# Gate rows of an mLSTM attention: sequence-wide scans against rows of a chunk and head

## What was changed

The max scan still runs over the sequence on 40 partitions, in three scans with nothing between them. Six matmuls with 0/1 matrices (`moves`) then bring its result, by chunk, into one PSUM tile of 96 rows (chunk and head) by 129 columns, the first being the scan's value before the chunk. All other gate operations are done once on these 96 rows by 128 columns, with the gates loaded a second time in that layout (`fic`). The results go to three tiles `AB` of 32 rows each of decays, their remainders, sources and theirs; a chunk is picked from a tile by the scale `slots`, which has a 1 for the rows of that chunk and head. On TensorE three warm-ups replace seven, and the products of steps 0 and 1 come ahead of the first log weights and those of step 2 right behind log weights 1. The clearing of the two `kq` buffers changes engines, and some loads change their order. The functions `pattern`, `select`, `scores`, `in_chunk` and all behind the attention stay.

```diff
-WARM_UP = 7
+WARM_UP = 3
...
-GATE_PARTS = [(0, 2 * CH), (2 * CH, 4 * CH), (4 * CH, S)]
-PART_OF = [0, 0, 1, 1, 2, 2]
+SCAN_PARTS = 3
+ROWS_G = NCC * H
+SLOTS = 4
...
-    g_f, g_i = g_fi[:, 0], g_fi[:, 1]
-    g_m, g_A = [at(f"g_{n}", R_H + 26624 + 3072 * j, [GR, S]) for j, n in enumerate("mA")]
-    g_ah = at("g_ah", R_H + 20480 + 3072 * 4, [GR, S], F32R)
-    g_bh = at("g_bh", R_X1 + 6144, [GR, S], F32R)
-    g_reset = at("g_reset", R_X1 + 3072, [GR, S])
-    g_ea = at("g_ea", R_X1 + 9216, [GR, S])
+    g_mx = at("g_mx", R_H + 26624, [GR, 1 + S])
+    fic = at("fic", R_H + 29760, [ROWS_G, 2, CH])
+    c_f, c_i = fic[:, 0], fic[:, 1]
+    c_A = at("c_A", R_H + 30784, [ROWS_G, CH])
+    c_ah = at("c_ah", R_H + 31296, [ROWS_G, CH], F32R)
+    c_bh = at("c_bh", R_H + 31808, [ROWS_G, CH], F32R)
+    c_one = at("c_one", R_H + 32320, [ROWS_G, CH])
+    c_ea = at("c_ea", R_H + 32832, [ROWS_G, CH])
+    moves = at("moves", R_H + 33344, [GR, 224])
...
-    AB = [at("AB0", R_X1, [P, S], F32R), at("AB1", o + 47296, [P, S], F32R)]
+    AB = [at(f"AB{n}", o + 47296 + 512 * n, [P, CH], F32R) for n in range(3)]
+    slots = at("slots", o + 48832, [P, SLOTS, 6])
...
+    M_BANK = S_BANK[0:ROWS_G, 0:1 + CH]
+    G_SCAN, G_DECAY, G_SOURCE, G_SOURCE_HI, G_SOURCE_LO, G_DECAY_LO = SCAN_PARTS, 8, 10, 11, 12, 13
+
+    def place(cc):
+
+        b, c = cc // NC, cc % NC
+        return (b, c) if c < SLOTS else (2, 2 * b + c - SLOTS)
+
+    def hi_count(group):
+        return (2, 7, 5)[group]
+
+    def lo_count(group):
+        return (0, 4, 2)[group]
...
     def p_bank(n):
-        return BANK[n % 2 if n < NG // 2 else 0]
+        return BANK[6 if n == 2 else n % 2 if n < NG // 2 else 0]
...
-            sp.dma_start(g_fi[:, :, 0:2 * CH], a["fi"][:, :, 0:2 * CH]).then_inc(ld_gates, 16)
-            sp.dma_start(g_fi[:, :, 2 * CH:S], a["fi"][:, :, 2 * CH:S]).then_inc(ld_gates2, 16)
+            sp.dma_start(g_fi[:, :, :], a["fi"]).then_inc(ld_gates, 16)
+            sp.dma_start(fic[:, :, :], a["fic"]).then_inc(ld_chunks, 16)
...
             load_qk(0)
             load_kv(0)
-            load_o(0)
             load_qk(1)
             load_kv(1)
+            load_o(0)
+            sp.dma_start(sel_raw[:, :, :].rearrange("p g m -> p (g m)"), a["sel"]).then_inc(ld_sel, 16)
             load_scaled(1)
             load_o(1)
+            sp.dma_start(turned_rows[:, :], a["turned"]).then_inc(ld_rows, 16)
             load_piece(sp, 0)
...
+            pe.wait_ge(ld_moves, 16)
+            for c in range(NC):
+                pe.wait_ge(gate_step, c // 2 + 1)
+                first = 24 - 8 * c if c < SLOTS else 120 + 8 - 8 * (c - SLOTS)
+                mm = pe.matmul(M_BANK, moves[:, first:first + ROWS_G], g_mx[:, c * CH:(c + 1) * CH + 1],
+                               start=(c == 0), stop=(c == NC - 1))
+            mm.then_inc(moved, 1)
+            for n in range(2):
+                products(n)
             pe.wait_ge(const_ready, 2)
             for n in range(2):
                 log_weights(n)
-                products(n)
+            products(2)
...
+            def decays_hi(group):
+
+                act.wait_ge(gate_step, G_DECAY)
+                act.activation(AB[group][0:32, :], c_A[32 * group:32 * group + 32, :], ACT.Copy).then_inc(hi_rows, 1)
...
+            def sources_hi(group):
+                act.wait_ge(gate_step, G_SOURCE_HI)
+                act.activation(AB[group][64:96, :], f32(c_bh[32 * group:32 * group + 32, :]),
+                               ACT.Copy).then_inc(hi_rows, 1)
...
+                act.wait_ge(hi_rows, hi_count(group))
+                if group == 0:
+                    act.wait_ge(gate_step, G_SOURCE_LO)
+                else:
+                    act.wait_ge(lo_rows, lo_count(group))
                 if cc >= 2:
                     act.wait_ge(logw_done, 2 * (cc - 1))
                 for g in range(2):
-                    act.activation(L[64:104, t, g], f32(AB[b][64:104, cols]), ACT.Copy,
-                                   scale=roles[64:104, 4 + g:5 + g]).then_inc(spread_l, 1)
+                    act.activation(L[64:P, t, g], f32(AB[group][64:P, :]), ACT.Copy,
+                                   scale=slots[64:P, slot, 4 + g:5 + g]).then_inc(spread_l, 1)
                 for j in range(4 if b == 1 else 0):
-                    act.activation(R[0:GR, t, j], f32(AB[b][0:GR, cols]), ACT.Copy,
-                                   scale=roles[0:GR, j:j + 1]).then_inc(spread_r, 1)
+                    act.activation(R[0:64, t, j], f32(AB[group][0:64, :]), ACT.Copy,
+                                   scale=slots[0:64, slot, j:j + 1]).then_inc(spread_r, 1)
...
                 if n == 1:
-                    gates_hi(1)
-                if n == 2:
+                    act.activation(c_ah[:, :], c_A[:, :], ACT.Copy).then_inc(hi_rows, 1)
+                if n == 3:
+                    decays_hi(2)
+                    sources_hi(2)
+                if n == 5:
+                    decays_hi(1)
                     sources_hi(1)
-                if n == 5:
-                    gates_hi(2)
-                if n == 6:
-                    sources_hi(2)
                 if n == 7:
-                    act.activation(g_ah[32:32 + H, :], g_A[32:32 + H, :], ACT.Copy).then_inc(ah_done, 1)
-                    act.activation(AB[1][0:H, :], g_A[32:32 + H, :], ACT.Copy).then_inc(ab_hi, 1)
-                    act.activation(AB[1][64:64 + H, :], f32(g_bh[32:32 + H, :]), ACT.Copy).then_inc(ab_hi, 1)
-                if n == 9:
-                    act.activation(g_ea[32:32 + H, :], g_A[32:32 + H, :], ACT.Exp).then_inc(ea_ready, 1)
+                    act.activation(c_ea[:, :], c_A[:, :], ACT.Exp).then_inc(ea_ready, 1)
...
             pattern(0)
-            gates_hi(0)
             act.activation(identr[:, :], ident[:, :], ACT.Copy).then_inc(const_ready, 1)
             act.activation(mask[:, :], mask_raw[:, :], ACT.Copy).then_inc(const_ready, 1)
+            pattern(1)
+            decays_hi(0)
             sources_hi(0)
             spread(0)
-            pattern(1)
             spread(1)
...
-            dve.memset(kq[:, 0].rearrange("p r a t -> p (r a t)"), 0.0).then_inc(clear[0], 1)
+            dve.memset(kq[:, 1].rearrange("p r a t -> p (r a t)"), 0.0).then_inc(clear[1], 1)
...
+            def gate_rows():
 
                 def ready(n):
-                    dve.wait_ge(gate_step, gates_at(part, n))
-
...
+                    dve.wait_ge(gate_step, n)
+
+                dve.wait_ge(ld_gates, 16)
+                dve.wait_ge(ones_ready, 2)
+                for part in range(SCAN_PARTS):
+                    first, last = part * 2 * CH, (part + 1) * 2 * CH
+                    if part > 0:
+                        ready(part)
+                    dve.tensor_tensor_scan(g_mx[:, 1 + first:1 + last], g_fi[:, 0, first:last], g_fi[:, 1, first:last],
+                                           NEG if part == 0 else g_mx[:, first:first + 1],
                                            ALU.add, ALU.max).then_inc(gate_step, 1)
+                dve.wait_ge(ld_chunks, 16)
+                dve.wait_ge(moved, 1)
+                dve.tensor_tensor(c_f, M_BANK[:, 0:CH], c_f, ALU.add).then_inc(gate_step, 1)
+                ready(4)
+                dve.scalar_tensor_tensor(out=c_f, in0=M_BANK[:, 1:1 + CH], scalar=-1.0, in1=c_f, op0=ALU.mult,
+                                         op1=ALU.add).then_inc(gate_step, 1)
+                ready(5)
+                for b in range(B):
+                    dve.memset(c_f[32 * b:32 * b + H, 0:1], 0.0).then_inc(gate_step, 1)
+                ready(7)
+                dve.tensor_tensor_scan(c_A[:, :], c_one[:, :], c_f, 0.0, ALU.mult, ALU.add).then_inc(gate_step, 1)
+                dve.scalar_tensor_tensor(out=c_i, in0=M_BANK[:, 1:1 + CH], scalar=-1.0, in1=c_i, op0=ALU.mult,
+                                         op1=ALU.add).then_inc(gate_step, 1)
+                ready(9)
+                dve.tensor_tensor(c_i, c_i, c_A[:, :], ALU.subtract).then_inc(gate_step, 1)
+                ready(G_SOURCE)
+                dve.tensor_copy(c_bh[:, :], c_i).then_inc(gate_step, 1)
+                ready(G_SOURCE_HI)
+                dve.tensor_tensor(AB[0][96:P, :], c_i[0:32], f32(c_bh[0:32, :]), ALU.subtract).then_inc(gate_step, 1)
+                dve.wait_ge(hi_rows, 1)
+                dve.tensor_tensor(AB[0][32:64, :], c_A[0:32, :], f32(AB[0][0:32, :]),
+                                  ALU.subtract).then_inc(gate_step, 1)
+
+            gate_rows()
...
+                dve.tensor_tensor(R[0:64, t], f32(AB[group][0:64, :]).unsqueeze(1).to_broadcast([64, 4, CH]),
+                                  slots[0:64, slot, 0:4].unsqueeze(2).to_broadcast([64, 4, CH]),
                                   ALU.mult).then_inc(spread_r, 1)
...
+            def rows_lo(group):
+
+                rows = slice(32 * group, 32 * group + 32)
+                dve.wait_ge(hi_rows, hi_count(group))
```

(85 more changed lines are left out.)

76 lines of the change are left out of this document (10 added, 66 removed).

## The program it belongs to

```python
for t in range(S):
    m_new = np.maximum(f_gate[:, :, t] + m, i_gate[:, :, t])
    f_stab = np.exp(f_gate[:, :, t] + m - m_new)
    i_stab = np.exp(i_gate[:, :, t] - m_new)
    m = m_new
    C = f_stab * C + i_stab * outer(v_t, k_t)
    n = f_stab * n + i_stab * k_t
    y_t = sigmoid(o_t) * (C @ q_t) / max(|n . q_t|, 1)
```

## Where the time went without the edit

| | before |
|---|---|
| median time, us | 368.71 |
| profiled execution's own time, us | not recorded apart from the three runs |
| span of the profiled execution, us | 366.9 |
| TensorE busy, us (share) | 358.7 (98%) |
| VectorE busy, us (share) | 194.9 (53%) |
| ScalarE busy, us (share) | 156.1 (43%) |
| GpSimd busy, us (share) | 129.5 (35%) |
| TensorE share of the chain that ended last | 86% |
| granted TensorE clock, all 40 slices | 9 (90% or more) |

### One profiled run, no edit

The page is one execution under the profiler, slowest core; times in us unless marked ns, Lnnn a source line. Parts: engine busy times, 40 slices in busy tenths (PEclk is TensorE's granted clock), DMA queues, the critical chain, the costliest instruction groups (busy, mean ns, idle before and its releaser), DMA issues.

```text
span 366.9 us, 6146 instructions
## 1 busy us (share of the span) xinstructions
PE 358.7 (98%) x2339; PEld 347.7 (95%) x2339; DVE 194.9 (53%) x423; ACT 156.1 (43%) x331; POOL 129.5 (35%) x128
## 2 busy tenths in 40 slices
PE   8999999999999999999999999999999999999996
PEld 3788898999999999999999999999999999999996
DVE  7878764555343352144951786447934784431321
ACT  5678798789573232011341244505405302320310
POOL 6248888978988000010035300734414100000000
PEclk9999999999999999999999999999999999999999
DMA  6967999751534000013032100624051101001001
GB/s 157 254 177 226 244 311 287 209 161 55 147 105 132 20 0 2 18 30 119 1 109 71 56 0 8 226 59 157 2 161 38 36 2 54 0 20 37 1 18 38
DMA packets 18752, 34.36 MB, mean 94 GB/s; under 512 B 2636, under 2 KB 7892, under 8 KB 18724
## 3 DMA queue, kind: packets, MB, share of 16 engines
q1 hardware_dynamic: 17652, 32.40, 30.7%
q0 software_dynamic: 352, 1.31, 1.3%
q10 hardware_dynamic: 720, 0.27, 0.3%
HBM read 29.35 MB, written 4.62 MB: 93 GB/s over the span
## 4 chain that ended last, share of the span: by engine, by line
PE 86%; ACT 3%; DVE 1%; issue 1%; ACTq 0%; DVEq 0%
PE ps L724 32%; PE ps L701 25%; PE ps L704 4%; PE ps L703 4%; PE ps L583 4%; PE ps L659 3%; PE ps L833 3%; PE ps L637 3%; PE ps L677 2%; PE ps L568 2%; PE ps L809 1%; PE ps L559 1%; PE ps L593 1%; PE ps L556 1%; PE ps L539 1%
## 5 line engine op out<-in xcount | busy, mean ns | idle before, releaser
L1028 ACT ACTIVATE h_hi<-ps 128x384 fp32r<-128x384 f32 x88 | 43.2, 491 | 116.1 <-PE ps L704 116.0
L1282 DVE SCALAR_TENSOR_TENSOR h_lo<-ps,h_hi 128x384 fp32r<-128x384 f32 x88 | 48.8, 555 | 55.0 <-ACT h_hi L1028 53.7
L1288 DVE TENSOR_TENSOR xt<-ps,xt 128x320 f32<-128x320 f32 x24 | 11.8, 491 | 65.5 <-PE ps L724 65.4
L724 PE MATMUL ps<-ch_hi,h_hi 128*128 128x320 f32 x144 | 45.1, 313 | 0.0
L724 PE MATMUL ps<-ch_hi,h_lo 128*128 128x320 f32 x144 | 44.5, 309 | 0.0
L724 PE MATMUL ps<-ch_lo,h_hi 128*128 128x320 f32 x144 | 44.5, 309 | 0.0
L724 PE MATMUL ps<-m_hi,h_hi 128*128 128x320 f32 x120 | 37.4, 312 | 0.0
L724 PE MATMUL ps<-m_hi,h_lo 128*128 128x320 f32 x120 | 37.1, 309 | 0.0
L724 PE MATMUL ps<-m_lo,h_hi 128*128 128x320 f32 x120 | 37.0, 309 | 0.0
L701 PE MATMUL ps<-uT_hi,ch_hi 128*128 128x384 f32 x96 | 32.5, 338 | 0.3 <-DVE xt L1464 0.3
L701 PE MATMUL ps<-uT_lo,ch_hi 128*128 128x384 f32 x96 | 32.1, 335 | 0.0
(11 more groups left out here) (169 smaller groups left out, 874.9 us busy)
## 6 DMA issues: line engine op xcount, KB each, us to landing
ch_raw<-in_ch SPq DMA_DIRECT2D x11, 384.0 KB, 6.1
vk<-in_vk SPq DMA_DIRECT2D x12, 328.0 KB, 4.3
raw<-in_kq SPq DMA_DIRECT2D x16, 240.0 KB, 3.5
m_raw<-in_m SPq DMA_DIRECT2D x11, 320.0 KB, 4.2
kq<-in_kq SPq DMA_DIRECT2D x16, 192.0 KB, 4.7
og<-in_o SPq DMA_DIRECT2D x12, 160.0 KB, 4.7
x_scratch<-xt SPq DMA_DIRECT2D x12, 160.0 KB, 2.4
out<-xt SPq DMA_DIRECT2D x12, 160.0 KB
```

Of the source, the lines that this page charges most:

```text
L724: mm = pe.matmul(bank, h[hx][:, f, i * P:(i + 1) * P], w[wx][:, f], start=(f == 0 and hx == 0 and wx == 0), stop=(f == FCH[k] - 1 and hx = ...
L1028: act.activation(h[0][:, f], h_bank(k, f), ACT.Relu).then_inc(hhi_done, 1)
L1282: dve.scalar_tensor_tensor(out=h[1][:, f], in0=h_bank(k, f), scalar=0.0, in1=f32(h[0][:, f]), op0=ALU.max, op1=ALU.subtract).then_inc(hlo_ ...
L1288: dve.tensor_tensor(xt[:, tile], o_bank(n), xt[:, tile], ALU.add).then_inc(o_done, 1)
```

## Timing with the edit

The edit cost 0.57% of the run time.

The changed kernel takes 371.44 us (median of seven executions, 368.85 to 373.24) against 368.89 us for the kernel before, in turn on the same chip. The ratio is 1.0057, 95% interval 1.0038 to 1.0076: slower by 0.6%. The forecast was 367.6 us, and its range ended at 369.2.

What follows compares the result with a forecast made beforehand. TensorE, busy for 98% of the span, was taken as the bound. The start (-0.5 us) and the stretch behind it (-0.6 us) summed to -1.1 us, 367.6 us, 8 in 10 between 366.3 and 369.2.

Steps and rivals of the forecast that it cites:

- The chain ends near 9.8 us, log weights at 10.4: Kernel start: scans done at 6.6 us, about ten operations end near 9.8, first log weights at 10.4, 1.2 us later.
- Two groups of products are done by then: 2.1 us: Kernel start: two groups of QK products (2.1 us) done early if kq lands by 8 us; nets 0.9 us.
- The start gives -0.5 us: Kernel start: -0.5 us, after the serial path gives some of 0.9 us back; S0 near 12 us instead of 12.46.
- The stretch behind, freed of gate operations on VectorE: -0.6 us: From 14 to 30 us and the stretch before: some eighteen gate operations leave, four small ones come; counted as -0.6 us.
- The strongest way to the other side: the clock falls, 370.2 us: Kernel start: three warm-ups leave TensorE idle, clock falls, or kq lands late; about 370.2 us; slower by over 0.2%: 0.18.

## Looking back

### Why the prediction was wrong

The changed kernel took 371.44 us where 367.6 was forecast, 0.6% slower than the kernel before. **The main cause is the late start, and the clock that it cost.** The whole gate array in one load lands at 5.44 us instead of a third of it at 3.88, and ScalarE's small constants land late beside it (mask at 9.6 us). The first log weights start at 13.18 us instead of 9.18, and TensorE, idle for 2.8 us before them, lost its clock in six of seven executions. Two numbers show it: with the gate array in two loads again and nothing else changed the kernel took 368.63 us, 2.8 us less, and with three extra matmuls in the idle stretch and the loads left late it took 369.58 us, 1.9 us less. Of the 3.8 us over the forecast the one execution at a full clock (368.85 us) has 1.25; there the late start and the gain behind it just cancel.

Step by step:

- **"The chain ends near 9.8 us, log weights at 10.4."** This step failed. The operations on 96 rows were sized well (0.22 to 0.42 us each against 0.25 to 0.35), but two landings weren't: the gates at 5.44 instead of 4.4 us, and the constants, which the sum didn't have at all. ScalarE stood idle for 5.12 us until 9.60, then needed 2.1 us for patterns and conversions that the kernel before had begun at 4.37 us, and rounded the decays 1.8 us after they were ready. Even with two gate loads the log weights come at 11.57 us, 1.2 us over the estimate: the scans end at 7.13 us (0.5 later, waiting for the second part), the way over the selection matmuls back to VectorE takes 0.84 us instead of 0.5, the operations 2.7 us as counted, and the spreading 0.9 us instead of 0.6.
- **"Two groups of products are done by then: 2.1 us."** Mis-sized. The products did run in idle time (8.37 to 10.36 us), but what follows is the serial path log weights, exp, scores, and TensorE waits in it either way. In the kernel before with three warm-ups and products first TensorE was ahead by 0.21 us at 18 us, with three warm-ups alone by 0.11.
- **"The start gives -0.5 us."** The wrong sign: it gave a lag of 3.2 to 4.2 us at 18 us in variants with the gates in one load, and 4.92 in the profiled execution, which lost more to the clock. With the start repaired it was still 0.8 us behind.
- **"The stretch behind, freed of gate operations on VectorE: -0.6 us."** Right in sign, a third of its size, and half right in mechanism. TensorE gained 2.1 us between 18 and 50 us in the changed kernel and in all its variants but one: with 18 subtractions of 0.42 us put back on VectorE it gained 0.6, and the kernel took 1.7 us longer. These cost it 1.5 us near 23 and 30 us, where TensorE waits for VectorE; but 1.0 us of gain near 38 and 49 us stayed, where TensorE had waited 0.7 us for ScalarE, behind 2.5 us of gate roundings that the change also removed. The forecast counted idle time of TensorE to 30 us only (1.2 us) and left ScalarE's relief out.
- **"The strongest way to the other side: the clock falls, 370.2 us."** This is what happened; everything slower by over 0.2% was given 0.18. The one execution at full clock took 368.85 us and the six others 370.69 to 373.24. With three extra matmuls in the idle stretch ten of 12 executions kept the clock and the time was 369.58 us. In the changed kernel's trace, from 14 to 20 us the granted clock is 0.50 after TensorE had been idle for 2.8 us, and the mask matmul takes 0.79 instead of 0.47 us. The Trainium skill, "TensorE: Matmul & The Clock Gate", Part 1, says that "the default state is throttled, and activity releases the throttle"; these rows agree. The price was put too low by 1.2 us; my reading, not shown apart, is that it was laid on a start that was meant to be on time.

Not seen at all was the change of batch. In the profiled execution another 1.75 us was lost at 50 to 60 us, where TensorE waited 0.7 us for vk and 0.5 us for a GpSimd result; batch 1's first loads stand behind 1.15 MB of weights in the queue. With the output gate's load issued ahead of these weights in a kernel with a repaired start, the time went from 369.20 to 368.14 us; in the changed kernel and in the kernel before it left the median alone (371.35 and 368.86 us). How much it adds to the 371.44 is open.

The idea itself pays a little. At a lag of 0.8 us instead of 4.9 at 18 us the gain behind the start carries it past the kernel before: with two gate loads, constants reordered, the early output gate, one extra matmul in the idle stretch and a chain shorter by 0.5 us it took 367.75 us, ratio 0.998 (0.9961 to 0.9999). With one extra matmul more it took 368.83 us, as long as the kernel before.

### What to carry to other kernels

Cost a change at a kernel's start by landings first: list every load that the first dependent operation of each engine waits for, and what else is issued ahead of it or beside it; a single larger load that is issued faster can delay small ones on another queue. A kernel in which TensorE waits at the start needs something for it to do in every such stretch, placed where it doesn't stand before the work that is waited for; judge it over many executions, by the share at full clock and the median together, and not by one trace. An engine at half load still sets the pace if its side work stands in front of the operation that the bottleneck waits for. And when work is put back to test where a gain came from, compare place by place with the kernel before: the net can match the theory while half of the gain lies elsewhere.

### What the runs showed that was not expected

- Cutting a 240 KB load in two made unrelated 3 KB and 64 KB loads on another queue land 2.1 and 2.4 us faster after their issue. The 3 KB load took 4.3 to 5.1 us in six traces with the one-part load and 2.2 to 2.5 us in nine with two parts. The one-part load takes SyncE 0.41 us to issue, the two parts 1.01 and 0.81.
- More warm-up didn't help: with seven warm-ups instead of three the changed kernel took 372.83 against 371.44 us (within the scatter), its log weights started at 14.52 us, and four of six executions still lost the clock.
- The clock can fall early and behind little idle time: with two gate loads and the constants reordered it reads 0.50 from 9 to 12 us, around a wait of TensorE of 0.8 us for kq. And a low mean doesn't always cost time: the fastest execution of that kernel (367.72 us) has a mean of 0.995.
- The warm-up matmuls are 0.85 us apart till 5 us and 0.43 us apart from then in the kernel before, at a granted clock that the windows call 1.00 throughout: the same matmul at half the pace, so a 1.00 in the first microseconds isn't to be read as full speed.
- One kernel at full clock (two gate loads, constants reordered, two fillers) still has two clumps, 367.8 to 368.2 and 368.9 to 369.8 us. The kernel before has a few late executions at full clock, too (six of 29 above 369.6 us in one set). What makes them late is open.
